# Expert pieces spread over twelve places of a chunk's slot, with the next keys scaled and the next rows loaded ahead of some of them

### What does this kernel compute?

```python
def _attn_ref(q, k, v, beta):            # 4 x 8 heads, 768 tokens, 48 wide
    k_n = k / (np.linalg.norm(k, axis=-1, keepdims=True) + 1e-06)
    for t in range(S):
        kt, vt, bt = (k_n[:, :, t], v[:, :, t], beta[:, :, t, None])
        y[:, :, t] = np.einsum('bhd,bhde->bhe', q[:, :, t], state)
        v_old = np.einsum('bhde,bhd->bhe', state, kt)
        state = state + bt[:, :, :, None] * np.einsum('bhd,bhe->bhde', kt, vt - v_old)

def _moe_ref(x, w_a, w_b, w_out):        # 3072 tokens, 384 -> 1536 -> 384
    return ((x @ w_a) * (x @ w_b) @ w_out)

def _moe2_ref(x, modality_id, w_gate, modality_bias, w1, w2):   # 8 experts, 384 -> 1024 -> 384
    logits = x @ w_gate + modality_bias[modality_id]
    e_idx = np.argmax(logits, axis=1)    # one expert per token, scaled by its softmax weight
    ...
    for e in range(E):
        h = np.maximum(x[mask] @ w1[e], 0.0)
        out[mask] = gate_w[mask, None] * (h @ w2[e])

def reference(**kwargs):
    ...                                  # attention, then _moe_ref, then _moe2_ref
```

### What does the change do?

Each engine's work inside a slot is put in another order; no operation is added, taken away or resized. On ScalarE and VectorE the pieces, which stood in pairs at most places, stand one by one. On VectorE at_form moves ahead of the elimination steps of place 2 and ahead of the piece that follows them; for slots after the first it also moves ahead of norm_root. In slot 1, where there are no expert pieces, five low parts of dense weights move ahead of the norm sum. On GpSimd the triangle mask comes after seven pieces' moves where eight stood, and the load of the next rows after eight where ten stood.

```diff
--- before.py
+++ after.py
@@ -862,8 +862,8 @@
                     act.wait_ge(s_hs[j % 2], 16 * (j // 2))
                 copy(s_hi[j % 2], raw[:, j % RAW_PLACES, :]).then_inc(S["hi"], 1)
 
-            def hi_pieces(c, first, last):
-                for j in expert_pieces(c)[first:last]:
+            def hi_piece(c, i):
+                for j in expert_pieces(c)[i:i + 1]:
                     hi_expert(j)
 
             def x_split(c):
@@ -899,33 +899,38 @@
                 norm = 2 if c == 1 else c // 2 + 2 if c % 2 == 0 else GROUPS
                 if d >= 1:
                     y2_copy(d - 1)
-                hi_pieces(c, 0, 1)
+                hi_piece(c, 0)
                 a_copy(d, 0)
-                hi_pieces(c, 1, 2)
                 g_split(d, 0)
+                hi_piece(c, 1)
                 a_copy(d, 1)
-                hi_pieces(c, 2, 4)
                 g_split(d, 1)
+                hi_piece(c, 2)
                 if norm < GROUPS:
                     square(norm)
-                hi_pieces(c, 4, 6)
                 a_copy(d, 2)
+                hi_piece(c, 3)
                 if norm < GROUPS:
                     sqrt(norm)
                 g_split(d, 2)
-                hi_pieces(c, 6, 8)
+                hi_piece(c, 4)
                 a_copy(d, 3)
+                hi_piece(c, 5)
                 if run:
                     u_copy(c)
                 g_split(d, 3)
-                hi_pieces(c, 8, 10)
+                hi_piece(c, 6)
+                hi_piece(c, 7)
                 a_copy(d, 4)
+                hi_piece(c, 8)
                 if run:
                     y_copy(c)
                 g_split(d, 4)
-                hi_pieces(c, 10, 12)
+                hi_piece(c, 9)
                 a_copy(d, 5)
+                hi_piece(c, 10)
                 g_split(d, 5)
+                hi_piece(c, 11)
                 if run:
                     x_split(c)
 
@@ -1121,8 +1126,8 @@
                 dve.tensor_tensor(s_lo[j % 2], raw[:, j % RAW_PLACES, :], s_hi[j % 2].bitcast(F32), ALU.subtract
                                   ).then_inc(S["lo"], 1)
 
-            def lo_pieces(c, first, last):
-                for j in expert_pieces(c)[first:last]:
+            def lo_piece(c, i):
+                for j in expert_pieces(c)[i:i + 1]:
                     lo_expert(j)
 
             def x_split(c):
@@ -1177,62 +1182,69 @@
                 norm = 2 if c == 1 else c // 2 + 2 if c % 2 == 0 else GROUPS
                 if d >= 1:
                     take_logits(d - 1)
-                lo_pieces(c, 0, 1)
+                lo_piece(c, 0)
                 sub_part(c, 0)
                 g_form(d, 0)
                 if c == 1:
                     lo_dense(6)
                 g_split(d, 0)
+                lo_piece(c, 1)
                 if run:
                     v_scale(c)
-                lo_pieces(c, 1, 2)
                 sub_part(c, 1)
                 g_form(d, 1)
-                lo_pieces(c, 2, 4)
                 if c == 1:
                     for i in range(7, 9):
                         lo_dense(i)
                 g_split(d, 1)
+                lo_piece(c, 2)
+                if c == 1:
+                    for i in range(9, 14):
+                        lo_dense(i)
                 if norm < GROUPS:
                     norm_sum(norm)
                     norm_guard(norm)
                 if c == 1:
-                    for i in range(9, 14):
-                        lo_dense(i)
-                sub_part(c, 2)
-                lo_pieces(c, 4, 6)
-                if norm < GROUPS:
                     norm_root(norm)
                 if c + 3 < PAIRS:
                     at_form(c + 3)
+                sub_part(c, 2)
+                lo_piece(c, 3)
+                if c > 1 and norm < GROUPS:
+                    norm_root(norm)
                 g_form(d, 2)
                 if c == 1:
                     for i in range(14, ND):
                         lo_dense(i)
                 g_split(d, 2)
-                lo_pieces(c, 6, 8)
+                lo_piece(c, 4)
                 sub_part(c, 3)
                 if run:
                     r_sub(c)
                     kq_mask(c)
+                lo_piece(c, 5)
                 sub_part(c, 4)
                 g_form(d, 3)
                 if run:
                     r_add(c)
                 g_split(d, 3)
+                lo_piece(c, 6)
                 if run:
                     w_form(c)
                 sub_part(c, 5)
-                lo_pieces(c, 8, 10)
+                lo_piece(c, 7)
                 if c + 1 < PAIRS:
                     s_add(c)
+                lo_piece(c, 8)
                 sub_part(c, 6)
                 g_form(d, 4)
                 g_split(d, 4)
-                lo_pieces(c, 10, 12)
+                lo_piece(c, 9)
                 sub_part(c, 7)
+                lo_piece(c, 10)
                 g_form(d, 5)
                 g_split(d, 5)
+                lo_piece(c, 11)
                 if run:
                     x_split(c)
 
@@ -1465,13 +1477,13 @@
                         load_expert_piece(j + RAW_PLACES)
 
             def slot(c):
-                expert_piece_moves(c, 0, 8)
+                expert_piece_moves(c, 0, 7)
                 if c % 2 == 0 and c // 2 + 1 < GROUPS:
                     triangle(c // 2 + 1)
-                expert_piece_moves(c, 8, 10)
+                expert_piece_moves(c, 7, 8)
                 if c + 1 < PAIRS:
                     load_row(c + 1)
-                expert_piece_moves(c, 10, 12)
+                expert_piece_moves(c, 8, 12)
 
             for i in range(2):
                 pool.wait_ge(s_kt[i], 16)
```

### Where does the old version spend its time?

One profiled execution on the slowest core, in us unless ns is written; L12 is line 12 of the kernel. 1 busy time (PEld: TensorE's weight loads), 2 busy tenths in 40 slices (PEclk: granted clock), 3 DMA queues, 4 the chain that ended last, 5 costly groups with the idle time before them and its releaser, 6 DMA issues.

```text
span 993.4 us, 28279 instructions
## 1 busy us (share of the span) xinstructions
PE 889.1 (90%) x12016; PEld 863.0 (87%) x12017; DVE 493.5 (50%) x984; ACT 268.2 (27%) x447; POOL 296.9 (30%) x553
## 2 busy tenths in 40 slices
PE   4568998989898998999998999999847999999996
PEld 4557997989898997989898998999847999999995
DVE  6959754665556754665556633343471121222211
ACT  3232132323322232322323232323301222222221
POOL 4000032433423342432434242434302223232231
PEclk9999899989999999999999998999957999999998
DMA  9973257676866578675976475445465101721141
GB/s 324 361 206 86 87 155 171 205 235 198 240 178 212 172 234 199 215 217 178 251 198 201 148 234 185 153 146 164 163 245 184 49 32 55 241 100 48 36 143 60
DMA packets 149723, 171.57 MB, mean 173 GB/s; under 512 B 100815, under 2 KB 118097, under 8 KB 148080
## 3 DMA queue, kind: packets, MB, share of 16 engines
q0 software_dynamic: 33232, 116.03, 34.8%
q1 hardware_dynamic: 116384, 53.97, 21.1%
HBM read 101.28 MB, written 69.07 MB: 171 GB/s over the span
## 4 chain that ended last, share of the span: by engine, by line
PE 57%; DVE 18%; DMA 13%; issue 6%; ACT 2%; POOL 2%; SPq 0%; DVEq 0%; ACTq 0%; POOLq 0%
DMA expert_split_scratch<-work 11%; PE pab L647 6%; PE pab L649 6%; PE pab L648 6%; PE pab L622 3%; PE pab L624 3%; PE pab L623 3%; DVE work L1068 3%; PE pto L622 3%; DVE work L1072 3%; PE pto L624 3%; PE pto L623 3%; DVE work L1121 2%; PE px L791 2%; PE pr L791 2%
## 5 line engine op out<-in xcount | busy, mean ns | idle before, releaser
L647 PE MATMUL pab<-x_hi,wbuf 128*128 128x256 f32 x864 | 257.4, 298 | 1.9 <-DVE x_lo L1130 1.9
L648 PE MATMUL pab<-x_hi,wbuf 128*128 128x256 f32 x864 | 250.6, 290 | 0.0
L649 PE MATMUL pab<-x_lo,wbuf 128*128 128x256 f32 x864 | 250.3, 290 | 0.0
L647 PEld LDWEIGHTS pab<-x_hi,wbuf 128*128 128x128 f32 x864 | 170.6, 197 | 6.4 <-DVE x_lo L1130 2.3
L648 PEld LDWEIGHTS pab<-x_hi,wbuf 128*128 128x128 f32 x864 | 171.3, 198 | 0.0
L649 PEld LDWEIGHTS pab<-x_lo,wbuf 128*128 128x128 f32 x864 | 171.1, 198 | 0.1
L1458 POOL DMA_DIRECT2D expert_split_scratch<-work x128 | 69.3, 542 | 331.8 <-DVE work L1121 323.9
L1121 DVE TENSOR_TENSOR work<-work 128x384 fp32r<-128x384 f32 x128 | 69.7, 554 | 83.9 <-DMA expert_split_scratch<-work 56.6
L622 PE MATMUL pto<-wbuf,g_hi 128*128 128x392 f32 x288 | 100.7, 350 | 2.7 <-DVE g_lo L1144 2.4
L624 PE MATMUL pto<-wbuf,g_lo 128*128 128x392 f32 x288 | 98.2, 341 | 1.1 <-issue 1.1
L623 PE MATMUL pto<-wbuf,g_hi 128*128 128x392 f32 x288 | 98.1, 341 | 0.0
(11 more groups left out here) (170 smaller groups left out, 1661.8 us busy)
## 6 DMA issues: line engine op xcount, KB each, us to landing
expert_split_scratch<-work POOLq DMA_DIRECT2D x256, 192.0 KB, 3.5
work<-we_in POOLq DMA_DIRECT2D x128, 192.0 KB, 4.2
work<-a_in POOLq DMA_DIRECT2D x12, 1792.0 KB, 9.9
wbuf<-expert_split_scratch SPq DMA_DIRECT2D x24, 384.0 KB, 6.6
wbuf<-expert_split_scratch SPq DMA_DIRECT2D x12, 768.0 KB, 9.6
work<-a_in SPq DMA_DIRECT2D x12, 512.0 KB, 5.6
inverse_in_scratch<-work SPq DMA_DIRECT2D x12, 512.0 KB, 6.3
work<-a_in SPq DMA_DIRECT2D x6, 768.0 KB, 6.7
```

The costliest lines, as they stand in the source:

```text
L647: pe.matmul(to, w_hi, x_h, start=(k == 0), stop=False)
L648: pe.matmul(to, w_lo, x_h, start=False, stop=False)
L649: mm = pe.matmul(to, w_hi, x_l, start=False, stop=(k == KD - 1))
```

### How fast was the old version?

| what | value |
|---|---|
| time before, median of 3 | 989.53 us (987.9 to 997.37) |
| the profiled execution: its own time | 995.18 us |
| the profiled execution: span | 993.4 us |
| TensorE matmul busy | 889.1 us (90%) |
| VectorE busy | 493.5 us (50%) |
| ScalarE busy | 268.2 us (27%) |
| GpSimd busy | 296.9 us (30%) |
| mean granted clock of TensorE | 0.952 |

### What happened to the run time?

Faster: a run takes 0.7% less time than it did.

The changed kernel takes 987.05 us (median of 20 runs, 979.92 to 993.97); the kernel before, 994.74 us over as many runs (987.9 to 999.99; the 989.53 us shown above were the first three of these). The ratio is 0.993, with a 95% interval from 0.9904 to 0.9956. The change gives back 0.7%, where 3% was forecast. The profiled execution has a span of 981.4 us, against 993.4.

A forecast was written before the change was run, and what follows sets the result against it. TensorE was taken to bound the chunk slots, stopping for two late VectorE results. 989.5 us less 21 for stops and 9 for clock gave 959.5, predicted as 960 us, range 944 to 983.

The forecast's parts named there:

- Row loading adds nothing on the path: GpSimd's row load, moved ahead of two piece moves, waits for the same products as before; counted as no added time.
- The gain from removed stops and clock: In the chunk slots, TensorE's stops for two VectorE results shrink by 21 us and granted clock gives back 9 us.
- the stops for keys and values: TensorE's waits for key scaling (18.0 us) and subtraction from the values (10.0 us); 75% of 28 us goes, 21 us.
- 9 us for the clock: TensorE's granted clock drops behind stops, 0.50 after one; over the dozen stops 9 us is given back.
- the key scaling's place: On VectorE the scaling follows the norm guard, so two pieces and the norm operations leave its path; stops 18.0 us.
- the keys' part of the sum: Share of the 21 us from TensorE's stops for the scaled next keys, 18.0 us in 7 stops, 75% taken away.
- The way to the other side: Single pieces 5 and 11 wait for stores ahead of ScalarE's copy and splits; eleven slots lose 3 us, about 992 us.

### Why was the prediction too optimistic?

Forecast were 960 us and a gain of 3%; measured were 987.05 us against 994.74, a gain of 0.7%. Some 5 us of the distance come from the start of the sum, 989.5 us, the median of three runs; twenty gave 994.74.

**The main cause of the measured outcome.** The change holds a gain of 38 us and a loss of 30 us. The gain comes from placing the expert pieces one by one. The loss is the load of the next rows, which GpSimd's queue now issues ahead of the store of piece 8 rather than behind the store of piece 9. With the row load alone put back behind ten piece moves, the changed kernel took 956.83 us, 30.2 us less. With the row load alone moved in the kernel before, it took 1042.54 us against 995.4. Both runs agree on the cause. What is open is how much of the delay comes from the place in the queue and how much from busy DMA engines.

**"Row loading adds nothing on the path": the step that failed.** The sum held this term at nothing; it measured 30 us. The prediction looked at what the row load waits for, which is the same in both places, and not at what waits behind it. It moves 1792 KB and takes a median of 8.7 us to land in the kernel after. The store of piece 8 was issued 0.53 us behind it and had freed its buffer only 8.4 us later, while the buffer of a store issued 1.8 us ahead of it was free within 2.5. Piece 10 needs that buffer on ScalarE, its low part stands ahead of the last gated product on VectorE, and the transposes on TensorE wait for that product: 19.5 us of stops in 8 slots, none of which exist before, and a granted clock of 0.50 behind the one that was looked at. Where the row load is back, the clock is 1.00 over the slots. In the kernel before the row load stood behind the last store that this slot's pieces need.

The Trainium skill, "DMA: Bandwidth & Descriptors", section "Two DMAs through the same engine are not ordered", says that within one queue of one DMA engine descriptors start in order. By that rule a store behind the large load on the same queue starts after it, and the traces fit: in the slot around 400 us the row load landed 8.1 us after its issue and the store, issued 0.53 us later, also 8.1 us after its own, while the store ahead of the load landed in 2.4. The Trainium skill, "DMA: Bandwidth & Descriptors", section "Issuing engines are not separate DMA queues", says that transfers started by different engines run on the same 16 DMA engines and interleave. With the row load on ScalarE's queue the DMA engines were busy for a share of 0.97 from 389 to 397 us, the buffers came free 7.5 to 7.7 us after the stores were issued, and the kernel took 978.67 us, so 21.8 of the 30.2 us stayed; that fits shared engines. How they took turns between the two queues no run here shows.

**The gain from removed stops and clock: right in kind, too small in size, and laid to the wrong part.** The prediction took 21 us for the stops for keys and values and 9 us for the clock. Without the row load's move the change gives 38 us: all 28 us of these stops are gone, and from 140 to 680 us the granted clock is 1.00 where it was 0.96. Both terms were too small: three quarters of the stops were counted and all went, and for the clock 38 less 28 leaves 10 us, while an estimate from the two clock values, 4% of 540 us, gives some 20. The two effects overlap, and how the 38 us divide between them stays open. And 18 us of the stops were put down to the key scaling's place. Moving the scaling alone gave 1000.04 us against 995.4, no gain: the stops went over to the subtraction from the values, 31.1 us where there had been 10. Taking the pieces singly, with the scaling where it was, gave 961.42 us against 999.22, a ratio of 0.9626; with the scaling moved too it was 0.9633, the same within the intervals. The stop was seen at the scaling because that was the first result of VectorE that TensorE needed; what made it late was the pieces ahead of it, which stood in pairs and waited for stores two pieces back. Placed singly, their waits for stores fell from about 100 us to 20 on ScalarE. Fewer pieces also stand ahead of both results in that kernel, four and five instead of six and eight, and no run tells this from the spacing. The prediction had counted two pieces out of the scaling's way, but with piece 2 no longer followed by piece 3 it was three. That the keys' part of the sum came out near its size was luck: the stops went, but moving the scaling, to which they were put down, saved nothing by itself.

**The way to the other side: the right family, the wrong trigger.** The prediction named pieces that wait for a store ahead of the slot's last splits, at piece 11 and 3 us a slot, and gave a slower kernel 3%; the outcome fell within 1%, which had 11%. Such a stop came, at piece 10 with 0.8 to 4.8 us in eight slots. It came from the row load, not from taking the pieces singly: with these alone there was one stop at the transposes, of 1.2 us.

### What carries over to other kernels?

When a large transfer moves ahead in a queue, look at what is queued behind it and who waits for that, not only at what the transfer itself waits for; move it behind the last small store that the current stage still needs. Before a stop is credited to an instruction's place, look whether the next result of the same engine would be late as well: here the move of that instruction alone only passed the stop on. Work that takes turns in two buffers, each emptied by a store, is worth placing one by one rather than in pairs, and sparsely ahead of a result that another engine awaits: a piece that follows at once on others waits for a store that was only just issued.

### What did the runs show of the hardware?

- A store of 192 KB whose buffer is free within 2.5 us when issued ahead of a load of 1792 KB takes 8.4 us behind it on the same queue, and 7.5 to 7.7 us when issued 0.8 to 2.4 us after such a load on another engine's queue, with the DMA engines busy for a share of 0.97. A separate queue did little to protect the small transfer.
- The granted clock fell behind a stop of a few us: it was 0.50 for the 3 us behind a stop of 4.80 us, in the changed kernel. With the stops gone it was 1.00 over 540 us, against 0.96 in the kernel before.
